# Small 64-key tiles, values by queries and late division in the first attention of a fused attention and mixing kernel

## What was changed

Local pairs are computed in 18 tiles of 32 queries against 64 keys, strided pairs in 11 tiles of 54 queries and keys (the last of 36). Both heads of a pair lie in one two-bank tile, four (local) or two (strided) query tiles above each other. The masks are added with two matmuls for a pair, and a small one for each head of a local pair fills the keys before the first token. The exponentials of both heads go to one tile of 128 columns, without their sums, so that one transpose turns both heads. The values are multiplied with queries on the partitions, and a column of ones beside the values gives the sums. VectorE then divides from PSUM into `x_tok`, and a new step, back, turns the result. The multiplications of the probabilities on VectorE and GpSimd are gone for this attention. The loads of the values are laid out anew, the prologue begins with a step "fill" on all banks, and the lists of steps of prologue and body are written out in a new order.

```diff
-LQ = 96
-L_T = S // LQ
+
+
+
+W = 64
+L_T = S // STRIDE
 R_N = S // STRIDE
-R_T = P // R_N
+R_T = W // R_N
 SQ = R_T * R_N
 S_T = (STRIDE + R_T - 1) // R_T
-S_LAST = S - SQ * (S_T - 1)
+COLS = (S_T * W + P - 1) // P
+ZONE_A = 2 * (2 * NT + 6) * 2 * D + 2 * S + 36
+PROBS = 6 * P
+
+DV = D + 1
...
+    ("fill",), ("prep", "s1", 0, 0, "acc"), ("copied", "s1", 0, 0), ("tail", "s1", 0, 0), ("scores", "s1", 0, 0),
+    ("max", "s1", 0, 0, 0), ("max", "s1", 0, 0, 1), ("warm", 1, "acc", 1), ("warm", 6, "turned", 0),
+    ("exp", "s1", 0, 0, 0), ("prep", "s1", 1, 0, "acc"), ("exp", "s1", 0, 0, 1), ("copied", "s1", 1, 0),
+    ("tail", "s1", 1, 0, 2), ("turn", "s1", 0, 0), ("scores", "s1", 1, 0), ("max", "s1", 1, 0, 0),
+    ("values", "s1", 0, 0), ("exp", "s1", 1, 0, 0), ("warm", 1, "acc", 1), ("prep", "s1", 2, 0, "acc"),
+    ("max", "s1", 1, 0, 1), ("norm", "s1", 0, 0), ("exp", "s1", 1, 0, 1), ("copied", "s1", 2, 0),
+    ("tail", "s1", 2, 0, 2), ("piece", 0), ("back", "s1", 0, 0), ("turn", "s1", 1, 0), ("scores", "s1", 2, 0),
+    ("max", "s1", 2, 0, 0), ("piece", 1), ("values", "s1", 1, 0), ("max", "s1", 2, 0, 1), ("exp", "s1", 2, 0, 0),
...
+    ("load",), ("prep", "s1", 0, 0), ("channel", 0, 0), ("done", "channel", 0, 0), ("copied", "s1", 0, 0),
+    ("channel", 0, 1), ("tail", "s1", 0, 0), ("channel", 1, 0), ("done", "channel", 0, 1), ("x2hi", 0),
+    ("scores", "s1", 0, 0), ("done", "channel", 1, 0), ("prep", "s1", 1, 0), ("channel", 1, 1),
+    ("max", "s1", 0, 0, 0), ("done", "channel", 1, 1), ("channel", 2, 0), ("channel", 2, 1),
+    ("done", "channel", 2, 0), ("done", "channel", 2, 1), ("exp", "s1", 0, 0, 0), ("max", "s1", 0, 0, 1),
+    ("copied", "s1", 1, 0), ("channel", 3, 0), ("x2hi", 1), ("x2lo", 0), ("done", "channel", 3, 0), ("x2lo", 1),
+    ("x2hi", 2), ("exp", "s1", 0, 0, 1), ("tail", "s1", 1, 0), ("channel", 3, 1), ("x2lo", 2),
+    ("done", "channel", 3, 1), ("turn", "s1", 0, 0), ("x2hi", 3), ("scores", "s1", 1, 0), ("x2lo", 3),
+    ("max", "s1", 1, 0, 0), ("exp", "s1", 1, 0, 0), ("v", 0), ("done", "v", 0), ("prep", "s1", 2, 0), ("v", 1),
+    ("copied", "s1", 2, 0), ("done", "v", 1), ("values", "s1", 0, 0), ("max", "s1", 1, 0, 1), ("tail", "s1", 2, 0),
+    ("exp", "s1", 1, 0, 1), ("v", 2), ("turn", "s1", 1, 0), ("scores", "s1", 2, 0), ("max", "s1", 2, 0, 0), ("v", 3),
+    ("done", "v", 2), ("v", 4), ("norm", "s1", 0, 0), ("done", "v", 3), ("exp", "s1", 2, 0, 0), ("prep", "s1", 3, 0),
...
+            return (STRIDE, L_T, STRIDE, L_T * STRIDE // P + 1) if local(p) else (W, S_T, SQ, COLS)
+
+        def parts(p):
+
+
+            return (0, 3), (3, tiles(p)[3])
+
+        def values_in(step, uses):
+
+
+            if step[4:]:
+                return [("turned", u, turned[u[0]]) for u in uses]
+            return [("wide", uses[0], wide[uses[0][0]][:, hh * 512:(hh + 1) * 512]) for hh in range(2)]
...
+            for hh in range(2):
+                if local(p):
+
+                    before_, own_ = [slice(hh * W + x * STRIDE, hh * W + (x + 1) * STRIDE) for x in range(2)]
+                    for dst, first, n in ((raw_v[before_, slot, 0:1, 0:D], 0, 1), (raw_v[own_, slot, :, 0:D], 0, L_T),
+                                          (raw_v[before_, slot, 1:L_T, 0:D], 0, L_T - 1)):
+                        eng.dma_start(dst, one[:, hh, first:first + n * STRIDE, :]
+                                     .rearrange("a (t p) d -> (a p) t d", p=STRIDE)).then_inc(s[f"v_loaded{slot}"], 16)
+                else:
+
+                    of = one[:, hh, :, :].rearrange("a (j r) d -> (a j) r d", r=STRIDE)
+                    for x in range(R_T):
+                        row = hh * W + x * R_N
+                        n = (STRIDE - x + R_T - 1) // R_T
+                        eng.dma_start(raw_v[row:row + R_N, slot, 0:n, 0:D], of[:, x:STRIDE:R_T, :])\
+                            .then_inc(s[f"v_loaded{slot}"], 16)
 
         @block.sync
...
-                elif kind == "norm" and step[4] == 1 and step[1] == "s1":
-                    rows, nt, w = tiles(step[2])
-
-                    wait_read(pool, "wide", note[step[1:4]][1])
-                    pool.wait_ge(s["recip"], c.at("recip", 1))
-                    pr = probs[0:rows, 1, 0:nt * P].rearrange("p (t n) -> p t n", n=P)[:, :, 0:w]
-                    g.tensor_tensor(pr, pr, rec[0:rows, 1, 0:nt].unsqueeze(2).broadcast_to([rows, nt, w]),
-                                    ALU.mult).then_inc(s["probs_pool"], 1)
-                elif kind == "norm" and step[4] == 1:
+                elif kind == "load":
+
+                    pool.wait_ge(s["zl"], c.at("zl"))
+                    g.memset(raw_v[:, :, :, D:DV], 1.0).then_inc(s["ones"], 1)
+                elif kind == "norm" and step[4:] == (1,):
...
                         wait_full(act, "turned", note[("turned", hh)])
                     if step[1] == "s1":
-                        rows, nt, w = tiles(step[2])
-                        for t in range(nt):
-                            e = a.activation(probs[0:rows, hh, t * P:t * P + w],
-                                             wide[slot][0:rows, t * P:t * P + w], ACT.Exp,
-                                             bias=nmax[0:rows, hh, t:t + 1],
-                                             accum_out=sums[0:rows, hh, t:t + 1])
+                        for t in range(tiles(step[2])[3]):
+                            at0 = hh * 512 + t * W
+                            e = a.activation(tiled[:, t, hh * W:(hh + 1) * W], wide[slot][:, at0:at0 + W], ACT.Exp,
+                                             bias=nmax[:, hh, t:t + 1])
                     else:
...
-                    else:
-                        rows, nt = P, len(GROUPS[step[2]])
+                        cols = tiles(step[2])[3]
+                        places = note[("values", step[2])]
+
+                        heads = [slice(0, 2)] if len({u for _, u, _ in places}) == 1 else [slice(0, 1), slice(1, 2)]
+                        made = []
+                        for hs in heads:
+                            place, u, bank = places[hs.start]
+                            if place == "wide":
+                                of = wide[u[0]][:, :].rearrange("p (h n) -> p h n", h=2)
+                            else:
+                                of = bank[:, :].unsqueeze(1)
+                            made.append(of[:, :, 0:cols * DV].rearrange("p h (t n) -> p h t n", n=DV))
+                            wait_full(dve, place, u)
+                            v_.tensor_scalar(den[:, hs, 0:cols].unsqueeze(3), made[-1][:, :, :, D:DV], EPS, None, ALU.add)\
+                                .then_inc(s["den"], 1)
+                        dve.wait_ge(s["den"], c.at("den", len(heads)))
+                        v_.reciprocal(rec[:, :, 0:cols], den[:, :, 0:cols]).then_inc(s["recip"], 1)
+                        dve.wait_ge(s["recip"], c.at("recip", 1))
+                        for hs, of in zip(heads, made):
+                            place, u, _ = places[hs.start]
+                            to = x_tok[:, 0:cols, :].rearrange("p t (h n) -> p h t n", h=2)[:, hs, :, :]
+                            v_.tensor_tensor(to, of[:, :, :, 0:D],
+                                             rec[:, hs, 0:cols].unsqueeze(3).broadcast_to([P, len(range(2)[hs]), cols, D]),
+                                             ALU.mult).then_inc(read[place][u[0]], 1)
+                        return
+                    nt = len(GROUPS[step[2]])
                     hh = step[4]
...
-                    if step[1] == "s1" and hh == 0:
-
-                        dve.wait_ge(s["recip"], c.at("recip", 1))
-                        w = tiles(step[2])[2]
-                        pr = probs[0:rows, 0, 0:nt * P].rearrange("p (t n) -> p t n", n=P)[:, :, 0:w]
-                        v_.tensor_tensor(pr, pr, rec[0:rows, 0, 0:nt].unsqueeze(2).broadcast_to([rows, nt, w]),
-                                         ALU.mult).then_inc(s["probs_dve"], 1)
-                    elif step[1] == "s3" and hh == 0:
...
                 elif kind == "scores" and step[1] == "s1":
                     p = step[2]
-                    rows, nt, w = tiles(p)
-                    slots = [free("wide", hh) for hh in range(2)]
-                    for slot in slots:
-
-
-                        for ta, tb in ((0, 1), (1, 4), (4, nt)) if local(p) else ((0, 4), (4, nt)):
-                            mask = mask_l[0:rows, min(ta, 1), :] if local(p) else mask_s[0:rows, :]
-                            mm(wide[slot][0:rows, ta * P:tb * P], ident_b[0:rows, 0:rows],
-                               mask.unsqueeze(1).broadcast_to([rows, tb - ta, P]),
-                               start=ta % 4 == 0, stop=True, skip_group_check=True)
+                    part, nt, rows, cols = tiles(p)
+                    slot = free("wide", 0)
+                    note[("scores", p)] = uses[0]
+                    if r == 0 and p == 0:
```

(147 more changed lines are left out.)

227 lines of the change are left out of this document (118 added, 109 removed), and 10 rows, old and new, of the table BODY.

## The computation

```python
B, H, S, D = q.shape          # 4, 8, 576, 64
scores = scale * np.matmul(q, k.transpose(0, 1, 3, 2))
rel = pos[:, None] - pos[None, :]
mask_local = (rel >= 0) & (rel < 32)
mask_strided = (rel >= 0) & (pos[None, :] % 32 == pos[:, None] % 32)
# heads 0-3 local, 4-7 strided; masked scores are -1e9
attn = softmax(scores)        # divided by (sum + 1e-09)
x = attn @ v                  # then laid out as B, S, 512
# layer 2
theta = x @ w_theta
y = w_tok_r @ (x * cos(theta)) + w_tok_i @ (x * sin(theta))
u = x + y
x2 = u + relu(u @ w_ch)
# layer 3: 4 experts of 64, each a causal attention over 576 tokens,
# mixed by the softmax of the top 2 of 4 gate logits
out = sum_e gate_e * (softmax(causal(q_e k_e^T / 8)) @ v_e @ wo_e)
```

## The kernel as it stood

| | before |
|---|---|
| time, median of 3 runs (lowest, highest) | 575.8 us (575.56, 576.6) |
| profiled execution's own time | 575.45 us |
| its span | 573.7 us |
| instructions in the profile | 11679 |
| TensorE (PE) busy, matmuls | 545.1 us (95%), x4473 |
| VectorE (DVE) busy | 348.9 us (61%), x843 |
| ScalarE (ACT) busy | 259.6 us (45%), x775 |
| GpSimd (POOL) busy | 130.4 us (23%), x131 |
| mean granted TensorE clock | 0.999 of full speed |

### Its profile

One profiled execution on the slowest core, in us unless ns is written; L12 is line 12 of the kernel. 1 busy time (PEld: TensorE's weight loads), 2 busy tenths in 40 slices (PEclk: granted clock), 3 DMA queues, 4 the chain that ended last, 5 costly groups with the idle time before them and its releaser, 6 DMA issues.

```text
span 573.7 us, 11679 instructions
## 1 busy us (share of the span) xinstructions
PE 545.1 (95%) x4473; PEld 467.0 (81%) x4473; DVE 348.9 (61%) x843; ACT 259.6 (45%) x775; POOL 130.4 (23%) x131
## 2 busy tenths in 40 slices
PE   6999999999999999999999999999999999999986
PEld 5777889989866799899876689999976679998764
DVE  1677856675888622476678741567677952343683
ACT  2874734555533541355553542255643454121453
POOL 4550710022221250011321152011131126000110
PEclk9999999999999999999999999999999999999999
DMA  9742046221000114211000012331000010000002
GB/s 224 178 115 77 1 112 158 67 49 27 2 0 1 38 47 112 66 43 30 14 1 2 19 65 55 83 83 23 22 1 1 1 75 10 1 2 1 0 1 83
DMA packets 73413, 27.13 MB, mean 47 GB/s; under 512 B 68624, under 2 KB 68624, under 8 KB 73360
## 3 DMA queue, kind: packets, MB, share of 16 engines
q1 hardware_dynamic: 68848, 24.38, 16.7%
q10 hardware_dynamic: 4512, 2.02, 1.3%
HBM read 21.67 MB, written 4.72 MB: 46 GB/s over the span
## 4 chain that ended last, share of the span: by engine, by line
PE 74%; DVE 15%; ACT 5%; issue 3%; POOL 2%; POOLq 0%; DVEq 0%; ACTq 0%
PE acc L1278 33%; PE wide L1278 14%; PE wide L1350 4%; PE turned L1447 4%; PE turned L1391 3%; PE wide L1371 3%; PE turned L1404 2%; DVE xt L1106 2%; PE turned L1421 2%; DVE nmax L1049 2%; PE turned L1489 2%; PE turned L1311 2%; ACT probs L902 2%; PE wide L1335 1%; DVE probs L1080 1%
## 5 line engine op out<-in xcount | busy, mean ns | idle before, releaser
L814 POOL TENSOR_TENSOR probs<-probs,rec 96x768 f32<-96x768 f32 (+1 forms) x16 | 21.7, 1354 | 204.2 <-DVE rec L1064 204.2
L910 ACT ACTIVATE pt<-turned 128x384 f32<-128x384 f32 (+3 forms) x64 | 30.8, 481 | 77.4 <-PE turned L1404 41.4
L895 ACT ACTIVATE probs<-wide,nmax 96x128 f32<-96x128 f32 (+1 forms) x176 | 61.5, 369 | 9.0 <-DVE nmax L1045 8.9
L823 POOL TENSOR_TENSOR probs<-probs,weight 128x128 f32<-128x128 f32 (+4 forms) x36 | 26.9, 767 | 145.9 <-DVE weight L1087 145.9
L902 ACT ACTIVATE probs<-wide,nmax 128x128 f32<-128x128 f32 (+4 forms) x72 | 39.0, 553 | 36.2 <-DVE nmax L1049 25.6
L1278 PE MATMUL wide<-w_tok_hi,z_hi 128*128 128x288 f32 x216 | 47.4, 300 | 0.0
L1278 PE MATMUL wide<-w_tok_hi,z_lo 128*128 128x288 f32 x216 | 46.0, 293 | 0.0
L1278 PE MATMUL wide<-w_tok_lo,z_hi 128*128 128x288 f32 x216 | 45.9, 293 | 0.0
L1049 DVE TENSOR_REDUCE nmax<-wide 128x1 f32<-128x128 f32 (+4 forms) x72 | 33.1, 512 | 13.1 <-PE wide L1376 13.0
L840 POOL TENSOR_TENSOR z_lo<-absf,z_hi 128x512 fp32r<-128x512 f32 x20 | 26.3, 1317 | 63.9 <-ACT z_hi L958 63.9
L1278 PE MATMUL acc<-xu_hi,w_ch_hi 128*128 128x288 f32 x128 | 39.3, 307 | 1.0 <-DVE xu_lo L1176 0.9
(11 more groups left out here) (190 smaller groups left out, 1458.9 us busy)
## 6 DMA issues: line engine op xcount, KB each, us to landing
raw_q<-in_q SPq DMA_DIRECT2D x32, 128.0 KB, 2.4
out<-o_sb SPq DMA_DIRECT2D x16, 256.0 KB, 2.0
raw_k<-in_k SPq DMA_DIRECT2D x28, 128.0 KB, 2.5
raw_v<-in_v SPq DMA_DIRECT2D x64, 31.5 KB
raw_v<-in_v SPq DMA_DIRECT2D x14, 120.0 KB
raw_r<-in_moe_w_tok_r SPq DMA_DIRECT2D x1, 1152.0 KB, 6.3
stage<-in_moe_w_theta ACTq DMA_DIRECT2D x2, 512.0 KB, 7.5
raw_i<-in_moe_w_tok_i SPq DMA_DIRECT2D x1, 1024.0 KB, 7.9
```

The costliest lines, as they stand in the source:

```text
L814: g.tensor_tensor(pr, pr, rec[0:rows, 1, 0:nt].unsqueeze(2).broadcast_to([rows, nt, w]), ALU.mult).then_inc(s["probs_pool"], 1)
L823: ins = g.tensor_tensor(pr, pr, weight[:, j:j + 1].broadcast_to([P, n]), ALU.mult)
L895: e = a.activation(probs[0:rows, hh, t * P:t * P + w], wide[slot][0:rows, t * P:t * P + w], ACT.Exp, bias=nmax[0:rows, hh, t:t + 1], accum ...
L910: ins = a.activation(dst, src, ACT.Copy)
```

## On the chip

New time over old: 0.9754, so faster.

| | before | after |
|---|---|---|
| time, median (lowest, highest) | 575.68 us (575.46, 576.6), 4 runs | 561.57 us (559.49, 564.17), 4 runs |
| ratio to before, 95% interval | | 0.9754 (0.971 to 0.9798) |
| profiled execution's own time | 575.45 us | 560.85 us |
| its span | 573.7 us | 559.0 us |

The changed kernel is 14.1 us faster. Its runs spread wider than those of the kernel before, over 4.7 us.

What follows compares the result with a forecast made beforehand. TensorE was taken to bound the kernel where the change acts. 575.8 us plus 15.6 for more small records, minus 17 for the new order and shorter path, made about 574 us, range 560 to 588.

Steps and rivals of the forecast that it cites:

- TensorE bounds the kernel where the change acts: First attention in body and prologue: TensorE busy 49.19 of 50 us and 37.54 of 45, so its work counts.
- One small record costs 35 ns, between 27 and 45: Local pair's scores and values: 144 small records at an estimated 35 ns, 5.0 us; the pair 2.0 us more.
- the two large terms: 15.6 us more TensorE work in three body batches, against 17 us gained by new order and shorter path.
- The new order and the shorter path give 17 us: Multiplications of probabilities leave the path between exp and turn, steps reordered: 4 us in prologue, 4 to 5 each body batch.
- 15.6 us of work: First attention in three body batches: 5.2 us more TensorE work each, from 2.0 a local and 0.6 a strided pair.
- The prologue gains 4 us: Prologue: new order and shorter path gain 4 us; idle TensorE there is 7.5 us in the first 45.
- The way to slower: Small records don't overlap deeper and cost 45 ns each: 13 us more in the body, 587 us; slower 0.40.

## Afterwards

### Why the prediction was right in its direction and wrong in its sum

**The outcome.** 561.57 us for 575.68, 14.1 us faster; forecast were 574 us, with a range of 560 to 588 that just held it. The main cause has two parts, and both are shown. First, TensorE's work in the first attention fell by about 3 us a batch, 9 us in the three body batches, because its small matmuls overlap in the array: when only their order inside a step was changed, so that they overlapped less, a batch grew by 4.1 us and the kernel took 575.0 us. Second, the new order of steps: with the old order from the second attention's first turn to the token mixing alone, steps that were not altered, a batch grew by 2.4 us and the kernel took 568.1 us. Neither part carries the gain without the other, since the small tiles with the whole body in the old order took 576.6 us. The prologue gave nothing.

**"TensorE bounds the kernel where the change acts."** Right. Each change in the price of the small records came back in full: by the timelines the steps grew by some 4.0 and 12.2 us a batch in the two orders with less overlap, and the batches grew by 4.1 and 12.2 us. 36.8 us of reads put back on ScalarE cost nothing that can be measured (559.5 us).

**"One small record costs 35 ns, between 27 and 45."** The sum for TensorE's work went by this price. This is the step that failed, and with it the sign of one of the two large terms. Measured are 11.8 ns for a local pair's scores, 12.5 for its values and 16 for a strided pair's scores (0.70 us for 44). The prediction forecast 5.2 us more TensorE work in a batch. (Its strided pair is priced at 37.5 ns a record, 3.3 us for 88; 35 ns would make 3.1.) By the starts of successive groups in the two traces, the first attention's share went from about 18.0 us to 14.9: scores 5.3 to 3.1, values 5.2 to 3.5, masks 3.3 to 1.6, and transposes 4.2 to 6.7, which now include those that turn the result back; waits ahead of the next group are counted in. Scores and values gave 3.9 us, the masks, of which there are fewer, 1.7 with a wait for keys in it, and the transposes took 2.5 back.

The price was taken from records of 64 columns that came every 45 ns in the second attention, read as a lower limit. They were of matmuls with 128 rows and 64 output partitions, and 45 ns was a mean of two things: they start in pairs 6 ns apart, and 12 of the 19 pairs that follow another one start 58 ns after it, 29 ns a record; the other seven start 106 to 159 ns after it. The changed matmuls have 64 rows and 32 output partitions, which gives eight places in the array, and neighbours lie on other rows and other output partitions. The mean of a record was 37 ns in the run where neighbours mostly shared both, 20.8 with alternating rows and 11.8 with both varied, 3.1 times less. On one place a record of 64 columns takes 56 ns, by the starts of single records, so the step with eight places runs 4.7 deep on average.

The kernel before already held a row that shows how much more four places give than two. In the scores of the second attention four records of 512 columns with 128 output partitions take 1.06 us to the next work; sixteen records with 64 output partitions, eight of them of 512 columns and eight of 64, take 1.02 us:

```profile
549.57 1.13 PE L1371 MATMUL wide<-k,q 64*128 64x512 f32 x4 [0.94 <-issue]
550.63 0.28 PE L1376 MATMUL wide<-mask_c,ident_b 128*128 128x128 bf16 x2
...
555.13 1.20 PE L1371 MATMUL wide<-k,q 64*64 64x512 f32 x16
556.15 0.21 PE L1376 MATMUL wide<-mask_c,ident_b 64*64 64x64 bf16 x4
```

The Trainium skill, page "TensorEngine Tiling (Array Packing)", section "Available Configurations", lists eight places for 64 rows by 32 columns, and its section "Key Properties" says that different ones load weights and multiply in parallel. By these sections the overlap was to be expected, and the runs agree with them in direction (56 ns a record on one place, 11.8 over eight). Its section "Instruction Overhead" gives about 60 cycles for each matmul, an estimate of 25 ns at 2.4 GHz. The 11.8 ns between records here are less than half of that; counted by the program's matmuls, of which each leaves two records, they are 23.6 ns. The starts of single records on different places lie mostly 6 to 7 ns apart, and the measurement decides.

**"The new order and the shorter path give 17 us."** This term was to be 4 us in the prologue, which gave none, and 4 to 5 in each body batch. In the body it can be counted in two ways. With the small tiles in place, the new order of the whole body is worth 4.4 us in the second batch (134.1 to 129.7 us) and 15.0 us by the medians (576.6 and 561.6), as much as forecast. But part of that only avoids the wait for the division that the old order brings with the new steps, and that the kernel before doesn't have. Against the kernel before, TensorE's idle time fell by 2.0 us a batch; the order of the unaltered steps alone was worth 7.5 us by the three batches and 6.5 by the medians. Of the relief of the other engines, ScalarE's sums brought nothing when tried, and the theta stretch kept its old length with the relief in place; the relief of VectorE and GpSimd was not tried by itself. Counted against the kernel before, two errors have opposite sign: 15.6 us of work that didn't come (with some 9 us saved instead), and 17 us of gains of which about 6 to 7 came. They left a forecast 12 us above the measured time. That the direction was right and the range held is in part luck: by its terms the forecast was 1.4 us below the kernel before, with a large term of the wrong sign in it.

**"The prologue gains 4 us."** Wrong. At first the lead was there: the second pair's scores started at 15.65 us instead of 18.90. Then TensorE waited 1.7 us for values and 3.2 us for keys of the third pair, and did its next work at a lower clock: granted was 0.62 of full speed on average between 18 and 26 us, between the two levels of 1.2 and 2.4 GHz. Up to 18 us it had been 1.00; the gap of 1.7 us ended at 18.3 us and that of 3.2 at 23.0. The third pair's scores started at 29.24 us, 2 us behind the kernel before, and theta at 46.44, 0.7 us behind. The windows of this stretch in the changed kernel (columns: stretch, its length, then busy time and records of PE, PEld, DVE, ACT, POOL, the granted clock, the DMA share and GB/s), the second row with the wait for keys:

```profile
12.00:18.00 6.00, 4.57 (x97) 3.22 (x95) 2.29 (x6) 3.75 (x17) 4.01 (x2) 1.00 1.42 169
18.00:26.00 8.00, 4.58 (x85) 3.89 (x86) 1.90 (x4) 2.83 (x9) 0.20 (x1) 0.62 0.74 134
26.00:46.00 20.00, 18.05 (x309) 12.86 (x311) 10.81 (x27) 11.00 (x35) 8.64 (x5) 0.98 0.60 165
```

The change loads each local pair's values as two overlapping sets, and HBM reads rose from 21.67 to 23.37 MB. Leaving out most of the second set for batch 0 cut the wait for keys from 3.2 to 0.3 us and gave 558.1 us, with the first theta at 44.3; but the run that only put ScalarE's sums back had it at 44.9 without any change of the loads. What TensorE waited for is the loads; the share of the wider copies in that stays open. The shorter work itself has a part in it: in the run with the least overlap (37 ns a record) TensorE was busy in all of the 8 us between 18 and 26 us and the clock stayed at 1.00, and theta came at 50.0 us. What shorter work gains in the prologue runs into the loads.

**What the order is worth depends on where it stands.** With the small tiles and the whole body in the old rules' order, the kernel took 576.6 us, no better than before. Part of this is the theta stretch. The other part, 1.8 us in the second batch, lies in the first attention, where TensorE waited 1.7 us a batch for VectorE's division ahead of the transposes that turn the result back. In the other two batches the granted clock was also lower in the stretch with this wait, 0.94, and the stretch 1.2 us longer still. So here the small tiles paid only with other TensorE work put between values, division and back. How much the new order would give the old tiles wasn't tried.

**The way to slower** (45 ns for a record, 587 us) didn't come. That it was no idle fear is seen in the run with the least overlap: at a mean of 37 ns a record the changed kernel took 601.1 us.

### What to carry to other kernels

Before pricing many small matmuls by the nearest row, ask on how many places of the array that row's neighbours lay, and whether its mean hides gaps; the starts of single records tell both. The order inside a step was worth threefold here, and the cheapest was to vary rows and output partitions from one matmul to the next. When a change comes with a new list of steps, split the batch into stretches by landmark products and look separately at stretches whose work is unchanged: here half of the gain lay there. Check with the whole batch that work hasn't only moved over a landmark. A division put behind a product adds a wait that needs other work beside it.

### What the runs showed of the hardware

- Float32 matmuls of 64 rows, 32 output partitions and 64 columns, mean of a record over a step of 72: 37 ns with one head after the other, 20.8 ns with alternating heads, 11.8 ns over eight places. On one place a record follows the last after 56 ns. Alternating heads also lie in different PSUM banks, so rows and banks weren't told apart.
- In the kernel before, with 96 output partitions and 128 columns, the records of the two heads start 6 ns apart, and the next pair follows after 109 ns. So two places overlap there, which fits the two heads on different rows. The mean over the step is 60 ns.
- Before the first theta matmul the granted clock fell in every profiled execution of the small tiles in which TensorE stood for loads: 0.62 in the changed kernel between 18 and 26 us, 0.57 in the run that put ScalarE's sums back, and with the small matmuls ordered by output partitions 1.00 there but 0.93 between 26 and 49 us. With one head after the other, where no load was waited for and TensorE was busy 31.6 of the 32.0 us from 18 us on, it stayed at 1.00. The changed kernel's times spread over 4.7 us where those of before spread over 1.1; its slowest run, 564.17 us, has the lowest mean clock, 0.990 against 0.994.
